# Stage 2 in 25 chunks of up to 500 tokens instead of 26 of 480

**Trace summary.** How to read it: one execution, slowest core, us unless ns; L and a number is a source line. 1 busy time by engine, 2 the same in 40 slices (tenths; PEclk the granted TensorE clock), 3 DMA queues, 4 the chain that set the end, 5 groups by cost and what they waited for, 6 DMA issues and landing times.

```text
span 972.4 us, 12834 instructions
## 1 busy us (share of the span) xinstructions
PE 960.6 (99%) x4662; PEld 808.4 (83%) x4662; DVE 755.5 (78%) x1418; ACT 675.8 (69%) x1356; POOL 24.8 (3%) x43
## 2 busy tenths in 40 slices
PE   8999999999999999999999999999999999999998
PEld 6668888888888888888888888888888888888887
DVE  3678788768788877797777797777787777887764
ACT  4587676677677667877677666767766667776766
POOL 6400000000000000000000000000000000000000
PEclk9999999999999999999999999999999999999999
DMA  9200000000000000000000000000000000000000
GB/s 361 78 1 11 20 3 21 20 3 21 20 1 21 21 12 10 21 11 11 21 17 5 21 18 4 21 21 12 10 21 16 6 21 18 4 21 20 10 2 21
DMA packets 26702, 23.73 MB, mean 24 GB/s; under 512 B 19216, under 2 KB 26128, under 8 KB 26128
## 3 DMA queue, kind: packets, MB, share of 16 engines
q1 hardware_dynamic: 26208, 22.41, 7.1%
q10 hardware_dynamic: 432, 0.51, 0.2%
HBM read 10.60 MB, written 6.39 MB: 17 GB/s over the span
## 4 chain that ended last, share of the span: by engine, by line
PE 94%; ACT 3%; DVE 2%; DMA 0%; issue 0%; DVEq 0%; ACTq 0%
PE ps L507 9%; PE ps L487 9%; PE ps L486 9%; PE ps L508 9%; PE ps L485 9%; PE ps L509 9%; PE ps L440 9%; PE ps L442 9%; PE ps L441 9%; PE ps L459 9%; PE ps L320 1%; PE ps L330 1%; PE ps L404 1%; PE ps L351 1%; DVE relu_lo L781 1%; ACT leaky L590 0%
## 5 line engine op out<-in xcount | busy, mean ns | idle before, releaser
L610 ACT ACTIVATE gelu<-ps 128x480 f32<-128x480 f32 x416 | 238.4, 573 | 264.8 <-PE ps L509 264.7
L791 DVE TENSOR_TENSOR gelu_lo<-gelu,gelu_hi 128x480 fp32r<-128x480 f32 x416 | 273.8, 658 | 165.1 <-ACT gelu_hi L611 164.8
L781 DVE TENSOR_TENSOR relu_lo<-leaky,relu_hi 128x480 fp32r<-128x480 f32 x416 | 273.8, 658 | 19.7 <-ACT relu_hi L591 5.9
L611 ACT ACTIVATE gelu_hi<-ps 128x480 fp32r<-128x480 f32 x416 | 235.4, 566 | 0.0
L593 ACT ACTIVATE leaky<-ps 128x480 f32<-128x480 f32 x395 | 228.6, 579 | 0.0
L779 DVE CAST relu_hi<-leaky 128x480 fp32r<-128x480 f32 x395 | 158.3, 401 | 5.2 <-ACT leaky L593 5.2
L440 PE MATMUL ps<-relu_lo,w_out_hi 128*128 128x480 f32 x416 | 159.8, 384 | 2.5 <-DVE relu_lo L781 2.4
L507 PE MATMUL ps<-y_lo,w_in_hi 128*128 128x480 f32 x416 | 158.4, 381 | 1.3 <-ACT gelu_hi L611 1.2
L508 PE MATMUL ps<-y_hi,w_in_lo 128*128 128x480 f32 x416 | 158.5, 381 | 0.0
L487 PE MATMUL ps<-gelu_hi,w_out_hi 128*128 128x480 f32 x416 | 158.3, 381 | 0.0
L486 PE MATMUL ps<-gelu_hi,w_out_lo 128*128 128x480 f32 x416 | 158.2, 380 | 0.0
(11 more groups left out here) (114 smaller groups left out, 594.7 us busy)
## 6 DMA issues: line engine op xcount, KB each, us to landing
out_chunks<-out_sb SPq DMA_DIRECT2D x26, 240.0 KB, 2.0
x_t<-x_transposed SPq DMA_DIRECT2D x5, 960.0 KB, 14.7
a_stack<-hi_t SPq DMA_DIRECT2D x192, 15.0 KB, 1.8
a_stack<-lo_t SPq DMA_DIRECT2D x192, 15.0 KB, 1.8
w_out_sb<-w_out SPq DMA_DIRECT2D x2, 1024.0 KB, 12.3
w_in_sb<-w_in SPq DMA_DIRECT2D x2, 1024.0 KB, 13.8
x_t<-x_transposed ACTq DMA_DIRECT2D x2, 240.0 KB, 4.4
x_t<-x_transposed SPq DMA_DIRECT2D x2, 240.0 KB, 4.1
```

What stands on the lines that cost most here:

```text
L781: nc.vector.tensor_tensor(relu_lo[:, p % DEPTH, :], leaky[:, p % DEPTH, :], relu_hi[:, p % DEPTH, :].bitcast(fp32), ALU.subtract).then_inc ...
L791: nc.vector.tensor_tensor(gelu_lo[:, f % DEPTH, :], gelu[:, f % DEPTH, :], gelu_hi[:, f % DEPTH, :].bitcast(fp32), ALU.subtract).then_inc( ...
```

**Starting point.**

| what | value |
|---|---|
| median of 3 runs | 974.52 us (974.16 to 974.62) |
| the profiled execution | 974.22 us |
| its span in the trace | 972.4 us |
| TensorE matmuls: busy | 960.6 us, 99% of the span |
| TensorE weight loads: busy | 808.4 us, 83% |
| VectorE busy | 755.5 us, 78% |
| ScalarE busy | 675.8 us, 69% |
| GpSimd busy | 24.8 us, 3% |
| granted TensorE clock, all 40 slices | 9 tenths or more |
| DMA over the span | 23.73 MB, 26,702 packets |

**Task.**

```python
def mab(q, kv):
    s = scale * (q @ kv.transpose(0, 2, 1))
    s = s - s.max(-1, keepdims=True)
    a = np.exp(s)
    a /= a.sum(-1, keepdims=True) + 1e-09
    return a @ kv
h = mab(I, x)                 # I: 32 inducing points, x: 12480 tokens
x = mab(x, h)
h1 = x @ moe_w_in;   x = np.maximum(0.01 * h1, h1) @ moe_w_out
h2 = x @ moe2_w_in;  out = (h2 / (1.0 + np.exp(-1.702 * h2))) @ moe2_w_out
```

**Modification.** The chunks of stage 2 take `SPAN` = 125 tokens of each quarter instead of 120: 24 chunks of 500 tokens and a last one of 480. Score groups 0 to 5 compute 512 columns each instead of 480, and the last group 128 instead of 256. The output tensor keeps its blocks of 480, so the tokens of a 500-token chunk lie in two blocks and are stored by two DMAs. Stage 1 stays in blocks of 120. Every operand in stage 2 that had width `TOK` = 480 has the width of its chunk.

```diff
-    CHUNKS, _, TOK = out_chunks.shape
-    N = CHUNKS * TOK
-    BLOCK = TOK // QUARTERS
+    BLOCKS, _, OUT_TOK = out_chunks.shape
+    N = BLOCKS * OUT_TOK
+    BLOCK = OUT_TOK // QUARTERS
     QTOK = N // QUARTERS
+    SPAN = 125
+    CHUNKS = -(-QTOK // SPAN)
+    TOK = QUARTERS * SPAN
...
-    TAIL = -(-(GROUPS1[LAST][1] - GROUPS1[LAST][0]) * BLOCK // SQUARE) * SQUARE
-    GROUPS2 = [(g * WIDE, WIDE) for g in range(LAST)] + [(QTOK - TAIL, TAIL)]
+    WINDOW = 512
+    TAIL = 128
+    GROUPS2 = [(g * 4 * SPAN, WINDOW) for g in range(LAST)] + [(QTOK - TAIL, TAIL)]
...
-        e_late = sb("e_late", [128, GROUPS - 2, WIDE], fp32)
+        e_late = sb("e_late", [128, GROUPS - 2, WINDOW], fp32)
...
+        def span(c):
+            return min(SPAN, QTOK - c * SPAN)
+        def width(c):
+            return QUARTERS * span(c)
+        def out_parts(c):
+            return (c * SPAN + span(c) - 1) // BLOCK - c * SPAN // BLOCK + 1
...
-                    sp.dma_start(out_chunks[t, :, :], out_sb[:, t % 2, :]).then_inc(out_stored[t % 2], 16)
+                    out = out_sb[:, t % 2, 0:width(t)].rearrange("c (q n) -> c q n", q=QUARTERS)
+                    for part in range(out_parts(t)):
+                        b = t * SPAN // BLOCK + part
+                        begin, end = max(t * SPAN, b * BLOCK), min(t * SPAN + span(t), (b + 1) * BLOCK)
+                        sp.dma_start(out_chunks[b, :, :].rearrange("c (q n) -> c q n", q=QUARTERS)[:, :, begin - b * BLOCK:end - b * BLOCK],
+                                     out[:, :, begin - t * SPAN:end - t * SPAN]).then_inc(out_stored[t % 2], 16)
...
-                        nc.tensor.matmul(y, w_tile(w_out1_hi, f), relu_lo[:, f % DEPTH, :], start=(f == 0), stop=False)
+                        nc.tensor.matmul(y, w_tile(w_out1_hi, f), relu_lo[:, f % DEPTH, 0:n], start=(f == 0), stop=False)
...
-                        nc.tensor.matmul(ps[:, h1_bank(n), 0:TOK], w_tile(g_stack, p), a_stack[:, i % 2, :],
+                        nc.tensor.matmul(ps[:, h1_bank(n), 0:width(i)], w_tile(g_stack, p), a_stack[:, i % 2, 0:width(i)],
...
-                            nc.scalar.activation(leaky[:, p % DEPTH, :], h1, ACT.Prelu, alpha=SLOPE).then_inc(relu_ready, 1)
+                            nc.scalar.activation(leaky[:, p % DEPTH, 0:w], h1, ACT.Prelu, alpha=SLOPE).then_inc(relu_ready, 1)
...
-                            nc.vector.tensor_copy(relu_hi[:, p % DEPTH, :], leaky[:, p % DEPTH, :]).then_inc(relu_hi_ready, 1)
+                            nc.vector.tensor_copy(relu_hi[:, p % DEPTH, 0:w], leaky[:, p % DEPTH, 0:w]).then_inc(relu_hi_ready, 1)
```

More of the change, by code:

```diff
@@ L28, in attention_moe_kernel @@
     EPS = 1e-9
-    assert QTOK == CHUNKS * BLOCK and M * QUARTERS == 128 and C == 128 and M == SQUARE
-    GROUPS1 = [(b, min(b + 4, CHUNKS)) for b in range(0, CHUNKS, 4)]
+    assert QTOK == BLOCKS * BLOCK and SPAN - BLOCK == 5 and M * QUARTERS == 128 and C == 128 and M == SQUARE
+    GROUPS1 = [(b, min(b + 4, BLOCKS)) for b in range(0, BLOCKS, 4)]
     GROUPS = len(GROUPS1)
@@ L36, in attention_moe_kernel @@
     WIDE = GROUPS1[0][1] * BLOCK
-    TAIL = -(-(GROUPS1[LAST][1] - GROUPS1[LAST][0]) * BLOCK // SQUARE) * SQUARE
-    GROUPS2 = [(g * WIDE, WIDE) for g in range(LAST)] + [(QTOK - TAIL, TAIL)]
+    WINDOW = 512
+    TAIL = 128
+    GROUPS2 = [(g * 4 * SPAN, WINDOW) for g in range(LAST)] + [(QTOK - TAIL, TAIL)]
+    assert (CHUNKS - 1) // 4 == LAST and 4 * SPAN <= WINDOW and (CHUNKS - 1) * SPAN >= QTOK - TAIL
     LAG_OUT1, LAG_IN2, LAG_OUT2 = 3, 5, 8
@@ L73, in attention_moe_kernel @@
         x_t = sb("x_t", [128, N], fp32)
-        e_early = sb("e_early", [128, 2, WIDE], fp32)
+        e_early = sb("e_early", [128, 2, WINDOW], fp32)
         early = ExitStack()
@@ L77, in attention_moe_kernel @@
         early.close()
-        e_late = sb("e_late", [128, GROUPS - 2, WIDE], fp32)
-        e_hi = sb("e_hi", [128, WIDE], fp32r)
-        hi_t = sb("hi_t", [128, WIDE], fp32)
-        lo_t = sb("lo_t", [128, WIDE], fp32)
+        e_late = sb("e_late", [128, GROUPS - 2, WINDOW], fp32)
+        e_hi = sb("e_hi", [128, WINDOW], fp32r)
+        hi_t = sb("hi_t", [128, WINDOW], fp32)
+        lo_t = sb("lo_t", [128, WINDOW], fp32)
         a_stack = sb("a_stack", [128, 2, TOK], fp32r)
@@ L100, in attention_moe_kernel @@
         h_t = sb("h_t", [128, 128], fp32)
[L101 to L107, removed]
+        e0 = sb("e0", [SPAN, 128], fp32)
+        a0 = sb("a0", [SPAN, 128], fp32)
+        pack = sb("pack", [SPAN, QUARTERS, 4, M], fp32)
+        peak0 = sb("peak0", [SPAN, QUARTERS], fp32)
+        mass0 = sb("mass0", [SPAN, 3, QUARTERS], fp32)
+        peak2 = sb("peak2", [128, GROUPS, WINDOW // SQUARE], fp32)
+        mass2 = sb("mass2", [128, 3, WINDOW // SQUARE], fp32)
         early = ExitStack()
@@ L258, in _ @@
                     g = c // 4
-                    first = c * BLOCK - GROUPS2[g][0]
+                    first = c * SPAN - GROUPS2[g][0]
                     sp.wait_ge(stack_turned, 2 * (g + 1))
@@ L264, in _ @@
                             source = (hi_t, lo_t)[s // 2]
-                            sp.dma_start(a_stack[s * M:(s + 1) * M, c % 2, q * BLOCK:(q + 1) * BLOCK].bitcast(fp32),
-                                         source[q * M:(q + 1) * M, first:first + BLOCK]).then_inc(stack_loaded[c % 2], 16)
+                            sp.dma_start(a_stack[s * M:(s + 1) * M, c % 2, q * span(c):(q + 1) * span(c)].bitcast(fp32),
+                                         source[q * M:(q + 1) * M, first:first + span(c)]).then_inc(stack_loaded[c % 2], 16)
             for half in range(2):
-                sp.wait_ge(out_stored[half], 16 * (CHUNKS // 2))
+                sp.wait_ge(out_stored[half], 16 * sum(out_parts(t) for t in range(half, CHUNKS, 2)))
         @block.gpsimd
@@ L409, in first_scores @@
                 for q in range(QUARTERS):
-                    last = nc.tensor.matmul(ps[0:BLOCK, FIRST_BANK[c], q * M:(q + 1) * M],
-                                            x_t_q[:, q, c * BLOCK:(c + 1) * BLOCK], h_t[:, 0:M], start=True, stop=True)
+                    last = nc.tensor.matmul(ps[0:SPAN, FIRST_BANK[c], q * M:(q + 1) * M],
+                                            x_t_q[:, q, c * SPAN:(c + 1) * SPAN], h_t[:, 0:M], start=True, stop=True)
                 last.then_inc(first_ready, 1)
@@ L416, in turn_first @@
                 for q in range(QUARTERS):
-                    last = nc.tensor.transpose(ps[:, TURN_BANK[c], q * BLOCK:(q + 1) * BLOCK],
-                                               pack[:, q, :, :].rearrange("p s m -> p (s m)"), ident[0:BLOCK, 0:BLOCK])
+                    last = nc.tensor.transpose(ps[:, TURN_BANK[c], q * SPAN:(q + 1) * SPAN],
+                                               pack[:, q, :, :].rearrange("p s m -> p (s m)"), ident[0:SPAN, 0:SPAN])
                 last.then_inc(first_turned, 1)
@@ L433, in iteration @@
                     if exists(t):
-                        y = ps[:, Y_BANK[t % 2], 0:TOK]
+                        y, n = ps[:, Y_BANK[t % 2], 0:width(t)], width(t)
                         if t == 0 and f % 4 == 0:
@@ L439, in iteration @@
                         pe.wait_ge(relu_split, t * TILES + f + 1)
-                        nc.tensor.matmul(y, w_tile(w_out1_hi, f), relu_lo[:, f % DEPTH, :], start=(f == 0), stop=False)
-                        nc.tensor.matmul(y, w_tile(w_out1_lo, f), relu_hi[:, f % DEPTH, :], start=False, stop=False)
-                        last = nc.tensor.matmul(y, w_tile(w_out1_hi, f), relu_hi[:, f % DEPTH, :], start=False,
+                        nc.tensor.matmul(y, w_tile(w_out1_hi, f), relu_lo[:, f % DEPTH, 0:n], start=(f == 0), stop=False)
+                        nc.tensor.matmul(y, w_tile(w_out1_lo, f), relu_hi[:, f % DEPTH, 0:n], start=False, stop=False)
+                        last = nc.tensor.matmul(y, w_tile(w_out1_hi, f), relu_hi[:, f % DEPTH, 0:n], start=False,
                                                 stop=(f == TILES - 1))
@@ L471, in iteration @@
                     if exists(t):
-                        out = ps[:, OUT_BANK[t % 2], 0:TOK]
+                        out, n = ps[:, OUT_BANK[t % 2], 0:width(t)], width(t)
                         hi_first = t == CHUNKS - 1 and f == TILES - 1
@@ L484, in iteration @@
                             pe.wait_ge(gelu_split, t * TILES + f + 1)
-                            nc.tensor.matmul(out, w_tile(w_out2_hi, f), gelu_lo[:, f % DEPTH, :], start=(f == 0), stop=False)
-                        nc.tensor.matmul(out, w_tile(w_out2_lo, f), gelu_hi[:, f % DEPTH, :], start=False, stop=False)
-                        last = nc.tensor.matmul(out, w_tile(w_out2_hi, f), gelu_hi[:, f % DEPTH, :], start=False,
+                            nc.tensor.matmul(out, w_tile(w_out2_hi, f), gelu_lo[:, f % DEPTH, 0:n], start=(f == 0), stop=False)
```

(54 more changed lines are left out.)

**After the run.** Run time stayed within half a per cent, down by 0.42%.

| | before | changed |
|---|---|---|
| median | 974.57 us of 6 runs (974.16 to 975.67) | 970.35 us of 6 runs (969.76 to 971.81) |
| ratio, with its 95% interval | | 0.9958 (0.9948 to 0.9969) |
| the profiled execution, and its span | 974.22 us, 972.4 us | 970.53 us, 968.3 us |
| matmuls in the page | 4,662 | 4,502 |

The changed kernel is 4.2 us faster.

The account below looks back on a forecast made before the run. Stage 2 was taken as bound by TensorE. From 974.5 us, 2.9 us came off for 160 fewer matmuls and 0.2 us went back for score matmuls and the last store: 971.8 us, range 970.7 to 973.4.

Parts of the forecast that it names:

- Stage 2 is bound by TensorE, and VectorE has room: Stage 2: 94% of the chain that ended last lies on TensorE; VectorE spends 1,717 ns on a step and has room.
- the rival in which slots of 2,000 bytes cost it its quick mode: VectorE's 401 ns cast slows, holding up one chunk in four by about 2 us; ends near 984 us; chance of slower 0.07.
- a term that the forecast put at nothing: Stage 2: operations of ScalarE and VectorE grow by 20 columns, as TensorE's step does, and their room stays; no time added.
- What is left over the columns, 18.4 ns, is a fixed cost of each matmul: Stage 2 matmuls of 480 columns: 218.4 ns less 200 ns at 2.4 GHz leaves 18.4 ns, paid per matmul whatever the width.
- the check against the fp32 matmuls of 512 columns: Starts lie 446 ns apart; two passes make 427 ns, 19 over; a rest in proportion to columns would have made 466.
- the 2.9 us that the forecast counted on: Stage 2: one chunk of 26 dropped, 160 of 4,160 matmuls fewer at 18 to 19 ns each, saving 2.9 us.
- So a cost by the column is ruled out: Stage 2 computes 12,480 tokens before and after, so a cost by column would save nothing; the rest was taken as fixed.
- The drain stays, and the last store adds 0.1 us: End of kernel: last chunk keeps 480 tokens, so the drain stays; its store in shorter pieces may add 0.1 us.

**Why the side was right and the size wrong.**

**The cause of the gain.** The 4.2 us came with the places of the buffers in SBUF, and next to nothing of it with fewer matmuls. With the chunks put back to 26 of 480 tokens, and every buffer left where the change puts it, the kernel took 970.47 us; the changed kernel took 970.35 and the kernel before 974.57 (974.19 beside that run). The price of a matmul, the time from its start to the start of the next in the stream of stage 2, is 217.2 ns for 480 columns in those buffers and 218.4 in the old ones: 1.12 ns in 4,160 matmuls is 4.7 us, and 3.7 to 4.1 were measured. The score matmuls give a little back: six groups of 512 columns instead of 480 take 0.06 us longer each in the traces, 0.3 us in all; the rest of the difference was not traced. The change moved the buffers without meaning to: its longer score tiles and `a_stack` shift `leaky`, the relu, gelu and y buffers and the output buffer. The first of them lies 1,440 bytes further on and begins at a multiple of 64 bytes, where it began 32 past one, and the four slots of a buffer lie 2,000 bytes apart instead of 1,920. A shift by 32 bytes alone, made by one unused tensor of 32 bytes a partition put into the kernel before, gave 2.8 us (971.40 against 974.19, ratio 0.9969, interval 0.9956 to 0.9981) and a price of 217.7 ns. The same tensor put into the changed kernel lost 1.7 us (972.08, with 226.9 ns instead of 226.4 for 500 columns). A tensor of 64 bytes in the kernel before gave 973.82, not to be told from before.

**Stage 2 is bound by TensorE, and VectorE has room: right for the stream of matmuls, wrong for its start.** 93% of the chain of waits is on TensorE after the change, and the cast at 500 columns took 411 ns, so the rival in which slots of 2,000 bytes cost it its quick mode did not come about. But in the first 30 us of stage 2 ScalarE and VectorE make the chain, and there the wider operations cost 0.9 us (29.3 to 30.2 us), a term that the forecast put at nothing.

**What is left over the columns, 18.4 ns, is a fixed cost of each matmul: this step failed.** The forecast took the 218.4 ns of a matmul of 480 columns as 200 ns at the 2.4 GHz level and a fixed rest, and paid it 160 times less. It was worked out from one width and one set of addresses, and the check against the fp32 matmuls of 512 columns could not tell a law from a coincidence. Over all runs the rest was 18.0 ns at 448 columns, 17.2 to 18.4 at 480, 18.1 to 19.0 at 500 and 20.0 at 512, and at 480 and 500 the same width had different rests by the place of the buffers alone. Two pairs of kernels have every buffer at the same place and differ in width. In the changed kernel's buffers 480 columns cost 217.3 ns and 500 cost 226.4, a step of 9.1 ns where a fixed rest makes 8.3. In buffers with slots 2,048 bytes apart 500 columns cost 227.3 ns and 512 cost 233.3, a step of 6.0 where it makes 5.0. Summed over 3,840 matmuls, the 0.8 ns between 9.1 and 8.3 take back 3.1 us; the 160 matmuls fewer, at 17.2 ns each, give 2.8. That is why fewer and wider matmuls brought next to nothing between 480 and 500 columns: 970.47 against 970.35 us. The traces of these two kernels have it a little better for the stream of matmuls, 1.4 us shorter with 25 chunks, and the slower start of stage 2 takes 0.7 to 0.9 of that back. So of the 2.9 us that the forecast counted on at most half a microsecond came, and the 4.2 that were measured came from the places of the buffers, for which it had no term on TensorE. The side was right by luck.

**So a cost by the column is ruled out: wrong too.** The forecast took it that such a cost saves nothing with fewer chunks, and dropped it. In both pairs at fixed places it is the nearer law: it makes 226.3 ns of 217.3 for 500 columns (226.4 measured) and 232.8 of 227.3 for 512 (233.3 measured). Over a wider range neither law is shown. At 448 columns the price was 204.7 ns, where a cost by the column makes 203.9 and a rest of 18.4 makes 205.1, but the buffers of that kernel lie at places of their own, and at 480 columns the places alone made 1.1 ns. Its time, 979.82 us (ratio 1.0056) in 28 chunks, doesn't settle it for the same reason. At 192 columns a matmul took about 110 ns, 30 over its columns, so at small widths something is paid by the matmul or by its weight load.

**The drain stays, and the last store adds 0.1 us: right in that neither cost anything.** The last copy starts 3.2 us before the end of the span before and 3.0 us after. The last chunk has a block of the output to itself and is stored in one piece. The stores in two parts took 2.4 to 3.7 us to land (medians by size), and no engine waited for them.

The Trainium skill, "TensorE: Matmul & The Clock Gate", section "Wait — 56ns, not 53.3ns?", gives back-to-back matmuls at 2.4 GHz as the time of their columns plus a fixed 2.5 ns or so. These runs disagree for this kernel of fp32r matmuls that load new weights each time: at 448 to 512 columns 17.2 to 20.0 ns are left over the columns, and the amount moved with the addresses. The measurement decides.

**What stays open.** How an address makes a price is not settled. In these kernels a shift by 32 bytes counted and one by 64 did not measurably. "At a multiple of 64 is faster" is too simple a rule for it: the slots of the changed kernel start 0, 16, 32 and 48 bytes past a multiple of 64, and the shift by 32 that cost it 1.7 us leaves them at the same four places in another order. The shifts moved neither the weights nor `a_stack` nor anything in PSUM, so what counts lies in the stage buffers or in how they lie against the rest. Whether it is TensorE's reads of the moving operand, or how they meet the reads and writes of ScalarE and VectorE in the same buffers, was not tried. Nor was the distance of the slots tried by itself: slots of 2,048 bytes (973.20 us) moved the base by 32 bytes past as well, and against the changed kernel with its base so moved (972.08) they leave 1.1 us that may be the distance. In the same way the shift by 32 bytes explains 2.8 us of the gain, and the 0.9 us from 971.40 to 970.47 may be the distance of 2,000 bytes, though the intervals of these two kernels overlap.

The price is also no property of one matmul. It is a mean over unequal ones: in the kernel with 448 columns and slots 1,792 bytes apart, the distance to the next start, in the records between 500 and 900 us, was 200.9 ns behind the last of the three matmuls that read the relu buffers and 207.5 behind the `g_stack` matmul, the same within 1 ns in each of 195 steps; with slots of 2,048 bytes and 500 columns it went from 225.0 to 230.8. With slots of 1,920 or 2,000 bytes it changed from step to step too. So a rest over the columns is read off the stream as a whole, and there is no ground for taking it as one fixed cost.

**What to carry to other kernels.**

When one engine runs back to back through thousands of equal instructions, half a nanosecond in each is microseconds, and any edit that changes the size of a buffer moves all the buffers behind it: before crediting a gain of under 1% to an edit's own logic, run the new places without the edit's logic, as was done here, or the logic in the old places. A kernel of this kind has a cheap experiment, an unused tensor of 32 bytes ahead of the hot buffers; here it gave 0.3%, two thirds of what the whole change gave. And a fixed cost that is read from one width should be measured at a second width with the same addresses before it is multiplied by a count.

**What the runs showed of the hardware.**

- The distance between back-to-back fp32r matmuls of 480 columns was 218.4, 218.1, 217.7 and 217.2 ns at four placements of the buffers, all at a granted clock of 0.999 or 1.0; of 500 columns 226.4, 226.9 and 227.3 ns at three.
- It goes with the places and not with the run: two kernels with the same addresses and 480 columns, one of 25 chunks and one of 26, gave 217.3 and 217.2 ns.
- At fixed places 20 columns more cost 9.1 ns (480 to 500) and 12 more cost 6.0 (500 to 512), where 2.4 GHz makes 8.3 and 5.0.
- Within one kernel the distance differs from matmul to matmul of a step: 200.9 to 207.5 ns at 448 columns, 225.0 to 230.8 at 500 with slots of 2,048 bytes.
- Weight loads whose records are 190 ns long started 110 ns apart when the matmuls were 192 columns wide, so the length of that record is not the least distance of two matmuls. The Trainium skill, "TensorE: Matmul & The Clock Gate", section "LDWEIGHTS (loading the stationary operand)", has a load take its columns over 1.2 GHz, by which 128 columns take an estimated 107 ns; the distance of the loads in this trace agrees, the length of the record doesn't.
